# Three small moves in the attention stage: a scatter, the bias preparation and a weight load, and a later split of x

## The chip, the cores and the metric

The kernel runs on one NeuronCore of a Trainium2 chip. The metric is the device time of one execution, in microseconds (us). The kernel before was timed three times: 981.23 us median, 977.92 lowest, 981.32 highest. Engines: TensorE (PE in the rows, PEld for its weight loads), VectorE (DVE), ScalarE (ACT), GpSimd (POOL), SyncE (SP), which only issues transfers.

## The reference

Three things are computed in a row: a delta-rule attention over 768 time steps for 4 x 8 heads of size 48, a dense product chain, and a mixture of 8 experts with one expert for each token.

```
for t in range(768):                        # state: 48 x 48 for each batch and head
    y[t]  = q[t] @ state
    v_old = k_n[t] @ state                  # k_n is k over its length
    state = state + beta[t] * outer(k_n[t], v[t] - v_old)
x = (a * b) @ w3 @ w_out                    # a = x @ w1, b = x @ w2; 3072 tokens, 384 -> 1024 -> 384
logits = x @ w_gate + modality_bias[modality_id]
e_idx, gate = argmax(logits), softmax(logits)[e_idx]
out = gate * (relu(x @ w1[e_idx]) @ w2[e_idx])
```

## The kernel before

The sequence is cut into units: 128 time steps of one of the 4 batches, all 8 heads, 24 units in all. Within a unit a triangular 64 x 64 system for each head and half is inverted by doubling, in five levels. Each level is a relay: TensorE products, ScalarE copies of the result to SBUF (`take_right`, `take_x`), a VectorE mask and transpose (`pick_part`), then the next products.

All engines are programmed by hand as sequences of turns, numbered u = -2 to 30. Turn u holds the inversion of unit u, the state step of unit u - 1 and the preparation of units u + 1 and u + 2. Each turn has six places (`at` 0 to 5) into which pieces of dense work are set, so that TensorE has something to do while the relay goes round. In turns 0 to 5 these pieces fold w3 into w_out (`fold`, 64 products, in eight columns, each from its own part of w3 that SyncE loads with `load_w3`) and split w1 and w2. From turn 6, place 2, on, the pieces belong to groups: a group is 4 units (512 tokens), and has 24 pieces, 16 `up` (x @ w1, x @ w2) and 8 `down`. Group c begins at turn 6 + 4c, place 2. There are 6 groups.

Products in full precision are made from two parts: a rounded upper part and the rest. `split_x` makes them of x: ScalarE copies three slices into the upper part, VectorE subtracts for the lower part, and `up(c, 0)` on TensorE waits for each slice (`x_ready`). Both do so just before a group begins; `group_begun(u, at, ahead)` says how many places ahead.

The first-level work of GpSimd in a turn is, in this order: `first_level(u)` (six instructions on the scores), `square(u + 2)`, `beta_mask(u + 1)`, `beta_keys(u + 1)`, `normalise(u + 2)`. `square` gives the squared keys, which VectorE sums in `sums(u + 2)` (L845). On VectorE `sums` stands in front of `pick_part(u, 1)`, so the relay of the turn stands behind it. `beta_keys` waits for the end of the state step (`y_done`), late in the turn.

The routing of a group is done during the next one: VectorE chooses the expert and computes each token's place (`choose`, `count`, `weigh`, `places`), and GpSimd writes the rows to DRAM with four indirect transfers (`scatter`, L562). The scatters of groups 0, 1 and 2 stand in turns 12, 16 and 20, directly behind `first_level`; those of groups 3 and 4 in turns 24 and 28, where no unit is left to prepare; the last comes at the end. The bias of each token (`modalities`, L981 to L988, seven small VectorE instructions each of which waits for the one before) is prepared once, in turn 4, place 0, in front of `take_rest` and `turn_first` (L904).

The expert stage starts at about 690 us, and the change does not touch it.

```
for at in range(SPLITS):
    piece = piece_of(u - 1, at)
    if piece and piece[0] and piece[1] == RANK:
        scatter(piece[0] - 1)
if live(u + 2):
    square(u + 2)
```

Of the kernel before, what the change touches and what calls it, by code (L numbers as in the profile page):

```python
# [96 lines left out]
def program(nc, a, out):  # L97
# [19 lines left out]
    with top:  # L117
# [165 lines left out]
        def live(u):  # L283
            return 0 <= u < UNITS
# [18 lines left out]
        def fold_turn(i):  # L303

            return next(u for u in range(1, FIRST_GROUP) for at in range(SPLITS) if i in folds_ended(u, at))
# [73 lines left out]
        def _(sp):  # L379
# [32 lines left out]
            def load_w3(i):  # L412

                since(sp, q["w3_in"], 16 * i)
                since(sp, q["w34_done"], i - W_SLOTS + 1)
                sp.dma_start(w3T[:, i % W_SLOTS], a["w3T"][:, :, i * P:(i + 1) * P]).then_inc(q["w3_in"], 16)
# [7 lines left out]
            def turn(u):  # L424
                if live(u + 3):
                    load_k(u + 3)
                for n in range(W_SLOTS, FT):
                    if u == fold_turn(n - W_SLOTS) + 1:
                        load_w3(n)
                    if n in (2 * u - 1, 2 * u):  # L430
                        load_w12(n)
                if live(u) and u:
                    load_v(u)
                if live(u + 2):
                    load_q(u + 2)
                if live(u - 2):
                    send(u - 2)
# [59 lines left out]
        def _(pool):  # L497
# [68 lines left out]
            def turn(u):  # L566
                if live(u):
                    first_level(u)
                for at in range(SPLITS):
                    piece = piece_of(u - 1, at)  # L570
                    if piece and piece[0] and piece[1] == RANK:
                        scatter(piece[0] - 1)
                if live(u + 2):
                    square(u + 2)
                if live(u + 1):
                    beta_mask(u + 1)
                    beta_keys(u + 1)
                if live(u + 2):
                    normalise(u + 2)
# [30 lines left out]
        def _(act):  # L610
# [108 lines left out]
            def dense(u, at):  # L719
                for i in folds_ended(u, at):  # L720
                    take_fold(i)
                for j in splits_of(u, at):
                    split_w(j)
                piece = piece_of(u, at)
                if piece:
                    c, k = piece
                    if k <= 2 * FT and k % 2 == 0:
                        if k:
                            upper_h(c, k // 2 - 1)
                        if k < 2 * FT:  # L730
                            take_a(c, k // 2)
                    if k == EXPS and c:
                        exps(c - 1)
                    if k in ROWS:
                        take_row(c, ROWS.index(k))
                for c in group_begun(u, at, 2):
                    split_x(c)

            def turn(u):
# [100 lines left out]
        def _(dve):  # L840
# [134 lines left out]
                ins.then_inc(q["dve_step"], 1)  # L975
                dve.wait_ge(q["dve_step"], steps[0])

            def modalities():
                dve.wait_ge(q["b_in"], 48)
                v = nc.vector  # L980
                link(v.memset(seen[:], 0.0))  # L981
                low_word = mod_id[:].bitcast(I32)[:, 0:2 * UNITS:2]
                link(v.tensor_copy(mod_is[:, 0], low_word))
                for m in range(2):
                    link(v.tensor_scalar(mod_is[:, 1 + m], mod_is[:, 0], float(m), None, ALU.is_equal))
                    link(v.tensor_tensor(mod_part[:, m], mod_is[:, 1 + m, :, None].to_broadcast([P, UNITS, E]),
                                         mod_row[:, m:m + 1, :].to_broadcast([P, UNITS, E]), ALU.mult))
                link(v.tensor_tensor(mod_bias[:], mod_part[:, 0], mod_part[:, 1], ALU.add))  # L988

            def choose(c):  # L990

# [46 lines left out]
            def dense(u, at):  # L1038
                if u == 0 and at == 5:
                    take_gate()  # L1040
                for i in folds_ended(u, at):
                    take_fold(i)
                for j in splits_of(u, at):
                    split_w(j)
                if u == 4 and at == 0:
                    modalities()
                piece = piece_of(u, at)
                if piece:
                    c, k = piece
                    if c and k == RANK:  # L1050
                        places(c - 1)
                    if k < 2 * FT and k % 2:
                        if k > 1:
                            lower_h(c, k // 2 - 1)
                        multiply(c, k // 2)
                    if k == 2 * FT:
                        lower_h(c, FT - 1)
                    if c and k == CHOOSE:
                        choose(c - 1)
                    if c and k == COUNT:  # L1060
                        count(c - 1)
                    if c and k == WEIGH:
                        weigh(c - 1)
                for c in group_begun(u, at, 1):
                    split_x(c)
# [575 lines left out]
```

## Time and profile before

| what | value |
|---|---|
| timed runs, median (lowest to highest) | 981.23 us (977.92 to 981.32) |
| profiled execution, its own time | 981.22 us |
| span of that execution in the trace | 979.3 us |
| TensorE busy | 890.2 us, 91% |
| VectorE busy | 497.3 us, 51% |
| ScalarE busy | 343.7 us, 35% |
| GpSimd busy | 278.5 us, 28% |
| mean granted TensorE clock | 0.96 |
| chain that ended last, share on TensorE | 78% |

The page's slices show the stages: the turns last until about 605 us, the rest of the dense work until about 680, the experts from about 690. In the slices of the turns TensorE is busy 90% or more in most, with the granted clock at full speed in most of them and a tenth or so lower in some. Busy time says only that a matmul is under way; the waits in front of single instructions say where TensorE stood. The gap between the profiled execution's own time and its span is 1.9 us.

### The profile page before, as it was taken

The numbers are of one execution on the slowest core, as the hardware profiler recorded it, in microseconds if no ns is written. First come the engines' busy times: TensorE is split into PE (matmuls) and PEld (weight loads), VectorE is DVE, ScalarE is ACT, GpSimd is POOL, SyncE is SP. The second block draws the span as 40 slices with busy tenths as digits, with TensorE's granted clock in tenths as the row PEclk, the third lists the DMA queues.
The fourth block names the chain that finished last, engine by engine and source line by source line (L and its number), as shares of the span: only waits on it lengthen the run. The fifth ranks groups of instructions, "written<-read, shape, count | busy, mean of one in ns | idle before, by whom it ended". The sixth has DMA issues, their size and how long they took to land.

```text
span 979.3 us, 29550 instructions
## 1 busy us (share of the span) xinstructions
PE 890.2 (91%) x11972; PEld 742.9 (76%) x11973; DVE 497.3 (51%) x891; ACT 343.7 (35%) x628; POOL 278.5 (28%) x296
## 2 busy tenths in 40 slices
PE   5999889999998999899989999996369999999996
PEld 4766557788776877697768878886259898999985
DVE  2566746666765577547745762233255333333332
ACT  1344334444543454335433532220243222222221
POOL 5345334444433444344434420011001101101010
PEclk9999898999998999999999999998579999999998
DMA  7324221111111111211111010101941111111110
GB/s 240 113 94 129 64 70 37 39 45 37 38 49 51 42 33 46 61 39 38 39 58 32 19 51 10 32 34 45 316 159 44 42 42 41 39 43 44 43 41 21
DMA packets 46570, 60.13 MB, mean 61 GB/s; under 512 B 9192, under 2 KB 39160, under 8 KB 45552
## 3 DMA queue, kind: packets, MB, share of 16 engines
q1 hardware_dynamic: 38640, 42.35, 14.4%
q0 software_dynamic: 3200, 9.56, 2.6%
q10 hardware_dynamic: 4608, 6.46, 2.4%
q8 instruction: 93, 1.52, 0.6%
q14 instruction: 29, 0.24, 0.1%
HBM read 42.26 MB, written 11.77 MB: 55 GB/s over the span
## 4 chain that ended last, share of the span: by engine, by line
PE 78%; DVE 6%; issue 5%; POOL 5%; ACT 2%; DMA 1%; SPq 1%; another core or an unknown queue 1%; ACTq 0%; DVEq 0%; POOLq 0%
PE banks L1422 18%; PE banks L1547 12%; PE banks L1561 11%; PE banks L1440 10%; PE banks L1283 4%; PE banks L1392 4%; PE banks L1350 3%; PE banks L1578 2%; PE banks L1360 2%; PE banks L1243 2%; PE banks L1372 2%; PE banks L1339 1%; DVE corr L879 1%; POOL nm L542 1%; DVE xr L939 1%
## 5 line engine op out<-in xcount | busy, mean ns | idle before, releaser
L1422 PE MATMUL banks<-xr,w12r 128*128 128x512 f32 x864 | 227.5, 411 | 0.0
L1422 PEld LDWEIGHTS banks<-xr,w12r 128*128 128x128 f32 x864 | 160.9, 194 | 36.6 <-issue 0.5
L1547 PE MATMUL banks<-experts,kept 128*128 x486 | 124.8, 412 | 11.0 <-DVE experts L1175 8.5
L1547 PEld LDWEIGHTS banks<-experts,kept 128*128 128x128 f32 x486 | 92.8, 196 | 32.5 <-issue 11.6
L1561 PE MATMUL banks<-experts,kept 128*128 x624 | 114.8, 340 | 0.0
L1440 PE MATMUL banks<-kept,hr 128*128 128x392 f32 x576 | 112.2, 347 | 0.0
L1561 PEld LDWEIGHTS banks<-experts,kept 128*128 128x128 f32 x624 | 107.1, 188 | 0.0
L1440 PEld LDWEIGHTS banks<-kept,hr 128*128 128x128 f32 x576 | 100.9, 188 | 2.0
L592 POOL DMA_INDIRECT out<-ys,xs x26 | 25.6, 984 | 260.9 <-DVE ys L1210 260.9
L530 POOL TENSOR_TENSOR kb<-keys,beta_sb 128x384 f32<-128x384 f32 x24 | 29.1, 1214 | 247.7 <-PE banks L1382 247.7
L628 ACT ACTIVATE inv<-banks 128x512 f16<-128x512 f32 x96 | 57.2, 596 | 97.2 <-PE banks L1283 88.7
L872 DVE TENSOR_TENSOR picked<-inv,masks_sb 128x512 f16<-128x512 f16 x96 | 47.9, 499 | 71.0 <-ACT inv L628 69.7
L634 ACT ACTIVATE inv<-banks 128x512 f16<-128x512 f32 x96 | 56.9, 593 | 51.7 <-PE banks L1286 45.0
L879 DVE STREAM_TRANSPOSE corr<-picked 128x512 f16<-128x512 f16 x96 | 68.3, 711 | 3.3
L826 ACT ACTIVATE kept<-banks 128x512 fp32r<-128x512 f32 x52 | 28.3, 596 | 104.4 <-PE banks L1578 104.4
L1283 PE MATMUL banks<-inv,corr 64*64 64x128 f16 x1152 | 47.8, 226 | 18.0 <-DVE corr L879 17.6
L1392 PE MATMUL banks<-wo_x,w3T 128*128 128x392 f32 x128 | 53.9, 548 | 2.3 <-issue 2.3
L945 DVE TENSOR_TENSOR asb<-asb,banks 128x512 f32<-128x512 f32 x48 | 33.0, 687 | 44.3 <-PE banks L1422 44.3
L562 POOL DMA_INDIRECT sorted_rows<-rows,place x24 | 23.4, 973 | 112.2 <-DVE place L1036 106.2
L1283 PEld LDWEIGHTS banks<-inv,corr 64*64 64x64 f16 x1152 | 37.3, 113 | 19.9 <-DVE corr L879 19.4
L1210 DVE TENSOR_SCALAR ys<-banks,xs 128x384 f32<-128x384 f32 x26 | 16.1, 618 | 71.4 <-PE banks L1561 71.4
L1166 DVE TENSOR_SCALAR hid<-banks 128x512 f32<-128x512 f32 x27 | 18.7, 691 | 63.8 <-PE banks L1547 63.8
(144 smaller groups left out, 1308.1 us busy)
## 6 DMA issues: line engine op xcount, KB each, us to landing
raw<-in_moe_w SPq DMA_DIRECT2D x6, 1536.0 KB, 7.7
kq<-in_qT SPq DMA_DIRECT2D x24, 256.0 KB, 2.7
xs<-sorted_rows ACTq DMA_DIRECT2D x28, 197.0 KB, 2.4
kraw<-in_k SPq DMA_DIRECT2D x24, 192.0 KB, 2.4
vals<-in_v SPq DMA_DIRECT2D x48, 96.0 KB, 2.4
w3T<-in_w3T SPq DMA_DIRECT2D x8, 512.0 KB, 4.5
w<-in_w SPq DMA_DIRECT2D x8, 384.0 KB, 4.6
xT<-yT SPq DMA_DIRECT2D x48, 64.0 KB, 2.1
```

Source lines behind the costliest of these rows:

```text
L628: nc.scalar.activation(inv[:, u % 2, 1].rearrange("p (k g) t -> p k (g t)", k=2), all_pairs(1), ACT.Copy).then_inc(right_taken[level], 1)
L634: nc.scalar.activation(inv[:, u % 2, 0].rearrange("p (k g) t -> p k (g t)", k=2), all_pairs(0), ACT.Copy).then_inc(x_taken[level], 1)
L872: nc.vector.tensor_tensor(picked[:], inv[:, u % 2, 1], masks[:, level - 1:level, :].to_broadcast([P, H, R]), ALU.mult).then_inc(masked[lev ...
L879: nc.vector.transpose(corr[:, u % 2, level % 2].rearrange("p g t -> p (g t)"), picked[:].rearrange("p g t -> p (g t)")).then_inc(part_read ...
L945: nc.vector.tensor_tensor(asb[:, j % 2], asb[:, j % 2], psum[:, UP + 1, :], ALU.mult).then_inc(q["h_made"], 1)
L1283: last = mm(pairs_of(g)[rows_of(x)], part, inv[rows_of(x), u % 2, :, g, :], start=True, stop=True)
L1350: last = mm(told_of(o)[rows_of(x), j, :], xfin[rows_of(x), u % 2, o * HH + j, :], rest[rows_of(x), o * HH + j, :], start=True, stop=True)
L1392: last = mm(psum[:, UP + i % 2, 0:WX], w3T[:, i % W_SLOTS, k, :], wo_x[:, k, :], start=(k == 0), stop=(k == FT - 1))
L1422: last = mm(psum[:, UP + w, :], w12r[:, p, w, k, j * P:(j + 1) * P], xr[:, r, k, :], start=(k == 0 and p == r), stop=(k == KT - 1 and p == 1))
L1440: last = mm(psum[:, UP + t % 2, 0:WX], hr[:, p, j, t * P:(t + 1) * P], w34r[:, r, j, :], start=(j == 0 and p == r), stop=(j == FT - 1 and ...
L1547: last = mm(psum[:, f, :], xsr[:, w, p, k, :], experts[:, bass.ds(slot * (2 * WE) + at, FF // 2)], start=(k == 0 and p == r), stop=(k == K ...
L1561: last = mm(psum[:, 4 + w, 0:DM], hTr[:, p, k, :], experts[:, bass.ds(slot * (2 * WE) + at, DM)], start=(k == 0 and p == r), stop=(k == FT ...
```

## The change

Four edits. The scatter of a turn is set behind `square` and `beta_mask`, in front of `beta_keys`. `modalities` is cut into three parts that stand in turns 2, 3 and 4, place 0. ScalarE's `split_x` moves one place later (`ahead` 1 where it was 2), so it stands in the same place as VectorE's. And SyncE loads a part of w3 in the turn in which its buffer comes free, behind `load_v`, where it did so in the next turn, in front of `load_v`.

```diff
@@ SyncE, turn(u)
                 for n in range(W_SLOTS, FT):
-                    if u == fold_turn(n - W_SLOTS) + 1:
-                        load_w3(n)
                     if n in (2 * u - 1, 2 * u):
                         load_w12(n)
                 if live(u) and u:
                     load_v(u)
+                for n in range(W_SLOTS, FT):
+                    if u == fold_turn(n - W_SLOTS):
+                        load_w3(n)
                 if live(u + 2):
                     load_q(u + 2)
@@ GpSimd, turn(u)
                 if live(u):
                     first_level(u)
+                if live(u + 2):
+                    square(u + 2)
+                if live(u + 1):
+                    beta_mask(u + 1)
                 for at in range(SPLITS):
                     piece = piece_of(u - 1, at)
                     if piece and piece[0] and piece[1] == RANK:
                         scatter(piece[0] - 1)
-                if live(u + 2):
-                    square(u + 2)
                 if live(u + 1):
-                    beta_mask(u + 1)
                     beta_keys(u + 1)
@@ ScalarE, dense(u, at)
-                for c in group_begun(u, at, 2):
+                for c in group_begun(u, at, 1):
                     split_x(c)
@@ VectorE
-            def modalities():
-                dve.wait_ge(q["b_in"], 48)
+            def modalities(part):
                 v = nc.vector
-                link(v.memset(seen[:], 0.0))
-                low_word = mod_id[:].bitcast(I32)[:, 0:2 * UNITS:2]
-                link(v.tensor_copy(mod_is[:, 0], low_word))
-                for m in range(2):
-                    link(v.tensor_scalar(mod_is[:, 1 + m], mod_is[:, 0], float(m), None, ALU.is_equal))
-                    link(v.tensor_tensor(mod_part[:, m], ...))
-                link(v.tensor_tensor(mod_bias[:], mod_part[:, 0], mod_part[:, 1], ALU.add))
+                if part == 0:
+                    dve.wait_ge(q["b_in"], 48)
+                    link(v.memset(seen[:], 0.0))
+                    low_word = mod_id[:].bitcast(I32)[:, 0:2 * UNITS:2]
+                    link(v.tensor_copy(mod_is[:, 0], low_word))
+                    return
+                m = part - 1
+                link(v.tensor_scalar(mod_is[:, 1 + m], mod_is[:, 0], float(m), None, ALU.is_equal))
+                link(v.tensor_tensor(mod_part[:, m], ...))
+                if m == 1:
+                    link(v.tensor_tensor(mod_bias[:], mod_part[:, 0], mod_part[:, 1], ALU.add))
@@ VectorE, dense(u, at)
-                if u == 4 and at == 0:
-                    modalities()
+                if 2 <= u <= 4 and at == 0:
+                    modalities(u - 2)
```

GpSimd's instructions at turn 12, before: `nm`, `inv` and `am` are the first level, `sorted_rows` the scatter, `ksq` the squared keys, `mb` the mask and `kb` the scaled keys.

```order
L549 TENSOR_TENSOR am<-am,planes_sb 128x512
L553 TENSOR_TENSOR nm<-am,nm 128x512
L562 DMA sorted_rows<-rows,place 28800x394 x4
L504 TENSOR_TENSOR ksq<-kraw 128x384
L521 TENSOR_TENSOR mb<-planes_sb,beta_sb 128x512
L530 TENSOR_TENSOR kb<-keys,beta_sb 128x384
L512 TENSOR_TENSOR keys<-kraw,norm 128x8x48
```

The same place in the changed kernel:

```order
L550 TENSOR_TENSOR am<-am,planes_sb 128x512
L554 TENSOR_TENSOR nm<-am,nm 128x512
L505 TENSOR_TENSOR ksq<-kraw 128x384
L522 TENSOR_TENSOR mb<-planes_sb,beta_sb 128x512
L563 DMA sorted_rows<-rows,place 28800x394 x4
L531 TENSOR_TENSOR kb<-keys,beta_sb 128x384
L513 TENSOR_TENSOR keys<-kraw,norm 128x8x48
```

The four transfers have moved past two instructions, and past nothing else; turns 16 and 20 read the same.

ScalarE's instructions at the start of turn 10, where group 1 begins, before: `rows` are the results of group 0's last pieces, `xr` the upper part of x, `inv` the relay's copies (L640 and L645 belong to unit 9, the L628 one to the first level of unit 10), `kq` the turned keys.

```order
L701 ACTIVATE rows<-banks 128x392
L684 ACTIVATE xr<-xT 128x512 x3
L640 ACTIVATE inv<-banks 128x512
L701 ACTIVATE rows<-banks 128x392
L645 ACTIVATE inv<-banks 128x512
L621 ACTIVATE kq<-banks 112x512
L628 ACTIVATE inv<-banks 128x512
```

The same place in the changed kernel:

```order
L703 ACTIVATE rows<-banks 128x392
L642 ACTIVATE inv<-banks 128x512
L703 ACTIVATE rows<-banks 128x392
L686 ACTIVATE xr<-xT 128x512 x3
L647 ACTIVATE inv<-banks 128x512
L623 ACTIVATE kq<-banks 112x512
L630 ACTIVATE inv<-banks 128x512
```

The three copies have moved past one relay copy and past the copy of a result that TensorE has still to finish, and now stand in front of the second relay copy. Turns 14, 18, and 22 read the same; at turn 26 there is no relay, and the copies move past `rows` alone; at turn 6 there is no `rows`, and they move past the relay copy alone.

SyncE's transfers in turns 4 and 5, before: `kraw` and `beta_sb` are the keys of a unit, `w3T` a part of w3, `w` a part of w1 and w2, `vals` the values, `kq` the queries, `xT` the results sent on.

```order
L386 DMA kraw<-in_k 128x384
L387 DMA beta_sb<-in_beta 128x8
L416 DMA w3T<-in_w3T 128x8x128
L422 DMA w<-in_w 128x768
L400 DMA vals<-in_v 64x384 x2
L393 DMA kq<-in_qT 128x512
L409 DMA xT<-yT 128x1x128
L409 DMA xT<-yT 64x1x128 x2
L409 DMA xT<-yT 128x1x128
L386 DMA kraw<-in_k 128x384
L387 DMA beta_sb<-in_beta 128x8
L416 DMA w3T<-in_w3T 128x8x128
```

The same two turns in the changed kernel:

```order
L386 DMA kraw<-in_k 128x384
L387 DMA beta_sb<-in_beta 128x8
L422 DMA w<-in_w 128x768
L400 DMA vals<-in_v 64x384 x2
L416 DMA w3T<-in_w3T 128x8x128
L393 DMA kq<-in_qT 128x512
L409 DMA xT<-yT 128x1x128
L409 DMA xT<-yT 64x1x128 x2
L409 DMA xT<-yT 128x1x128
L386 DMA kraw<-in_k 128x384
L387 DMA beta_sb<-in_beta 128x8
L400 DMA vals<-in_v 64x384 x2
```

The last part of w3, which was loaded in turn 5, is now loaded in turn 4.

## Rows read from the trace of the kernel before

**Rows 1.** Waits of VectorE's L845: us in total, times, longest us.

```profile
DVE norm L845 <- POOL ksq L504: 34.1, 13, 6.8
DVE norm L845 <- issue: 11.7, 2, 5.9
```

**Rows 2.** Timeline, TensorE in turn 12: start, duration, us; in brackets, idle before.

```profile
298.50 1.06 PE L1283 MATMUL banks<-inv,corr 64*64 64x128 f16 x16 [4.68 <-DVE corr L879]
299.49 4.21 PE L1422 MATMUL banks<-xr,w12r 128*128 128x512 f32 x9
```

**Rows 3.** Timeline, VectorE's L898, once a turn: turns 7, 8, 11, 12, 15, 16.

```profile
181.17 0.68 DVE L898 SCALAR_TENSOR_TENSOR xfin<-banks,inv 128x512 f32<-128x512 f32 x1
...
203.87 0.68 DVE L898 SCALAR_TENSOR_TENSOR xfin<-banks,inv 128x512 f32<-128x512 f32 x1
...
274.09 0.69 DVE L898 SCALAR_TENSOR_TENSOR xfin<-banks,inv 128x512 f32<-128x512 f32 x1
...
304.41 0.68 DVE L898 SCALAR_TENSOR_TENSOR xfin<-banks,inv 128x512 f32<-128x512 f32 x1
...
374.73 0.68 DVE L898 SCALAR_TENSOR_TENSOR xfin<-banks,inv 128x512 f32<-128x512 f32 x1
...
404.12 0.68 DVE L898 SCALAR_TENSOR_TENSOR xfin<-banks,inv 128x512 f32<-128x512 f32 x1
```

**Rows 4.** Groups by line, the scatter; timeline, GpSimd's `kb` of turn 12.

```profile
L562 POOL DMA_INDIRECT sorted_rows<-rows,place x24 | 23.4, 973 | 112.2 <-DVE place L1036 106.2 <-issue 6.0
...
310.54 1.74 POOL L530 TENSOR_TENSOR kb<-keys,beta_sb 128x384 f32<-128x384 f32 x1 [13.14 <-PE banks L1382]
```

**Rows 5.** Timeline, turn 24, during the scatter of group 3.

```profile
585.80 0.46 PE L1339 MATMUL banks<-state,kq 48*64 48x48 f32 x13 [1.09 <-issue]
585.85 0.60 ACT L634 ACTIVATE inv<-banks 128x512 f16<-128x512 f32 x1 [6.76 <-remote]
...
586.96 3.91 PE L1422 MATMUL banks<-xr,w12r 128*128 128x512 f32 x9
```

**Rows 6.** Timeline, turn 5, the last part of w3 and its product.

```profile
123.44 0.60 SPq L416 DMA_DIRECT2D w3T<-in_w3T  x1
...
128.42 0.71 DVE L879 STREAM_TRANSPOSE corr<-picked 128x512 f16<-128x512 f16 x1
128.91 0.90 PE L1392 MATMUL banks<-wo_x,w3T 128*128 128x392 f32 x2 [2.29 <-issue]
...
130.61 1.04 PE L1283 MATMUL banks<-inv,corr 64*64 64x128 f16 x16
```

**Rows 7.** Timeline, turn 4, the bias preparation and TensorE behind it.

```profile
97.15 0.07 DVE L981 MEMSET seen<- 128x8 f32 x1
...
99.55 1.01 DVE L985 TENSOR_SCALAR mod_is<-mod_is 128x24 f32<-128x24 f32 x1
...
101.56 1.08 DVE L988 TENSOR_TENSOR mod_bias<-mod_part 128x192 f32<-128x192 f32 x1
...
103.91 0.64 PE L1256 MATMUL banks<-nm,corr 64*64 64x64 f16 x16 [4.51 <-DVE corr L904]
```

**Rows 8.** Timeline, turn 10, the split of x for group 1.

```profile
239.41 1.66 ACT L684 ACTIVATE xr<-xT 128x512 fp32r<-128x512 f32 x3
...
240.76 3.82 DVE L939 TENSOR_TENSOR xr<-xT,xr 128x512 fp32r<-128x512 f32 x3
...
242.22 0.50 ACT L701 ACTIVATE rows<-banks 128x392 f32<-128x392 f32 x1 [0.66 <-PE banks L1440]
...
243.43 2.33 PE L1422 MATMUL banks<-xr,w12r 128*128 128x512 f32 x9
...
246.57 0.64 PE L1283 MATMUL banks<-inv,corr 64*64 64x128 f16 x16 [0.19 <-DVE corr L879]
```

**Rows 9.** Timeline, turn 6, TensorE behind the split for group 0.

```profile
148.59 0.64 PE L1305 MATMUL banks<-inv,corr 64*64 64x64 f16 x16 [2.93 <-ACT inv L640]
```

**Rows 10.** Timeline, turn 26, the split for the last group.

```profile
624.16 1.90 DVE L939 TENSOR_TENSOR xr<-xT,xr 128x512 fp32r<-128x512 f32 x3 [16.46 <-ACT xr L684]
```

More of the change, by code:

```diff
@@ L976, in link @@
                 dve.wait_ge(q["dve_step"], steps[0])
-            def modalities():
-                dve.wait_ge(q["b_in"], 48)
+            def modalities(part):
                 v = nc.vector
-                link(v.memset(seen[:], 0.0))
-                low_word = mod_id[:].bitcast(I32)[:, 0:2 * UNITS:2]
-                link(v.tensor_copy(mod_is[:, 0], low_word))
-                for m in range(2):
-                    link(v.tensor_scalar(mod_is[:, 1 + m], mod_is[:, 0], float(m), None, ALU.is_equal))
-                    link(v.tensor_tensor(mod_part[:, m], mod_is[:, 1 + m, :, None].to_broadcast([P, UNITS, E]),
-                                         mod_row[:, m:m + 1, :].to_broadcast([P, UNITS, E]), ALU.mult))
-                link(v.tensor_tensor(mod_bias[:], mod_part[:, 0], mod_part[:, 1], ALU.add))
+                if part == 0:
[6 more added lines that the diff above has]
+                link(v.tensor_scalar(mod_is[:, 1 + m], mod_is[:, 0], float(m), None, ALU.is_equal))
+                link(v.tensor_tensor(mod_part[:, m], mod_is[:, 1 + m, :, None].to_broadcast([P, UNITS, E]),
+                                     mod_row[:, m:m + 1, :].to_broadcast([P, UNITS, E]), ALU.mult))
+                if m == 1:
+                    link(v.tensor_tensor(mod_bias[:], mod_part[:, 0], mod_part[:, 1], ALU.add))
             def choose(c):
```

## The prediction

> **What bounds the kernel now.** I read the page first: TensorE is busy 91% of the span and the chain that ended last lies mostly on it, so only what TensorE stands waiting for is worth anything. Then the waits by engine and line, for the waits in the turns, then the timeline around the largest, and last the interval between two executions of one VectorE line that comes once a turn (L898), which gives each turn's length.
>
> The reader is to see three things. VectorE's L845 waits for GpSimd's squared keys 13 times, 34.1 us, and two more waits of up to 5.9 us, 11.7 together, stand under "issue" [rows 1]. The large ones lie in turns 12, 16 and 20, where a scatter stands in front of the squaring. In turn 12 TensorE then stands 4.68 us for the transposed mask that VectorE makes behind L845, and the next nine products take 4.21 us, where the same nine take 2.33 elsewhere [rows 2, 8]: the granted clock had fallen to its lower level, 1.2 GHz, behind that idle time. So a wait in this stage costs its own length and up to 1.9 us more for each nine products that follow. Last, turn 12 is 30.32 us long by L898 and turn 16 29.39, while turn 8, which has dense pieces of the same numbers and no scatter, is 22.70 [rows 3].
>
> **The scatter behind squaring and mask.** Nothing is added. By difference with turn 8 a scatter turn has 7.62 and 6.69 us too many [rows 3]; turn 8 also lacks the routing's products and small VectorE work, which stay. By parts, turn 12 loses 4.68 + (4.21 - 2.33) = 6.56 [rows 2, 8]. I take 6.4 for each of three turns, 19.2 us; the ends are 21 (by difference, the third like the second) and 13.5, the bare waits of about 4.5 each. What hides the scatter in its new place is GpSimd's wait for the state step: it stood 13.14 us in front of `kb` in turn 12 [rows 4]. That wait begins about 5 us earlier once mask and squaring go first, and ends about 6.6 earlier as the turn shrinks, so about 11.5 us remain. The four transfers take 4 x 0.97 us with 3 gaps of 6.0 / 21 = 0.29, so 4.8 us [rows 4]. Queued behind are `beta_keys` and `normalise`, for which `changes`, the next unit's transposes and SyncE's key load wait; they start no later. If the cover were gone they would be late by the excess. What is late next in the turn is the usual thing, the squared keys behind six first-level instructions, as in turn 8.
>
> This scatter has not yet run while ScalarE and TensorE were at work with a relay going, but for turn 24. There ScalarE stood 6.76 us in front of a copy whose release the trace can't name, TensorE 1.09 us for nothing that it shows, and nine products took 3.91 us [rows 5]: 1.09 + (3.91 - 2.33) = 2.7 us on TensorE. If the transfers' traffic holds up something that the sequencers need, it can meet the moved scatters too: 0 to 3 x 2.7 = 8.1 us. I take it in one of the three, -2.7.
>
> The Trainium skill speaks against this move: SBUF — State Buffer, "SBUF: two separate sides", says that descriptors of a GpSimd-issued transfer can't be written while VectorE runs a copy or the like in a two-port mode, and gives some 620 ns alone against 3100 ns beside one. The mean of the 24 scatter instructions here is 973 ns [rows 4], so no such starvation shows in them, though in turns 12, 16 and 20 VectorE itself stood idle beside them. By its figure four would take 12.4 us, an estimate, and overrun the cover by about 1 us a turn.
>
> **The third weight loads.** In turn 5 the last part of w3 is issued at 123.44 us, and its product waits until 128.91, 2.29 us under "issue" [rows 6]. Issued a turn earlier, it is there. Then the relay is late next: the transpose ends at 128.42 + 0.71 = 129.13, and L1283 began at 130.61, so 1.5 us are gained at once [rows 6]. Behind it the products ran at the lower clock; if the clock stays up some of 1.9 comes too [rows 2, 8]. Ends 1.3 and 3.3, I take 2.4. The load now stands in front of `load_q` and `send`, which wait for the end of the state step of the same turn anyway; their results are wanted a turn later. No cost.
>
> **The biases in three parts.** In turn 4 the seven instructions last from 97.15 to 101.56 + 1.08 = 102.64, 5.49 us, and TensorE stands 4.51 us for L904, which is behind them [rows 7]. Only the last three stay: 102.64 - 99.55 = 3.09 us, so L904 comes 2.4 us earlier, and 2.1 us of wait remain. That is about as long as the wait in turn 5, behind which the clock fell; if it stays up, up to 1.9 us more. Ends 2.0 and 4.6, I take 3.4. Parts 0 and 1 together are the 2.4 us taken out; they go to turns 2 and 3, where VectorE waits for other things. If the cover were gone they would cost 2.4; I take 0.2.
>
> **ScalarE's split of x one place later.** This is where I expect a loss. In turn 10 ScalarE copies from 239.41 on, while TensorE is busy, and VectorE's three subtractions end at 240.76 + 3.82 = 244.58; L1283 follows at 246.57 with only 0.19 us of wait [rows 8]. The copies now stand behind `rows`, which waits for TensorE's last piece and ends at 242.22 + 0.50 = 242.72. The first copy (1.66 / 3 = 0.55) ends at 243.3, where TensorE's first `up` had begun at 243.43 already. With three subtractions of 3.82 they would end at 247.1, 2.5 us later than now; with 1.90, as at turn 26 where GpSimd is idle, at 245.2, 0.6 later [rows 8, 10]. GpSimd will be at its mask by then, one instruction and not three, so I take 1.4, for turns 10, 14, 18 and 22: 5.6. At turn 26 copy and subtraction are uncovered too, 0.50 + 0.55 + 0.63 = 1.7, I take 1.6. In turn 6 it helps: `inv` no longer waits behind copies that wait for a transfer, and TensorE's 2.93 us there go [rows 9], but x itself comes no earlier. Ends 0 and 2.9, I take 1.0. Sum -6.2; ends -13 (2.5 in five groups) and -1.
>
> The Trainium skill has the rule for the two lengths: in SBUF — State Buffer, "Who interferes with whom", a VectorE instruction with two SBUF inputs and a GpSimd one that reads SBUF shut each other out for a whole instruction. By that rule the trace's 3.82 against 1.90 is 1.9 us of GpSimd's, and with the mask alone in the way the delay would be nearer 1.6 than 2.5.
>
> **The sum.** 19.2 - 2.7 + 2.4 + 3.4 - 0.2 - 6.2 = 15.9. The profiled execution took 981.22, which is the median of the timed runs within 0.01 us, so 981.2 - 15.9 = 965.3 us.
>
> **The rivals.** First, the relay's slack swallows the later split and nothing holds up the scatter: the sum is then 19.2 + 2.4 + 3.4 + 1.0 - 0.2 - 1.6 = 24.2, 957 us. For it speaks that ScalarE had finished its copies long before they were needed; against it that L1283 had 0.19 us of slack [rows 8]. Chance 0.17.
>
> Second, the hold-up of turn 24 comes in all three scatter turns (another -5.4), and in the groups' first turns the wait lowers the clock in two of five (-3.8): 15.9 - 9.2 = 6.7, 974.5 us. For it speaks that the trace shows both effects once; against it that the waits at the split come in pieces of under a microsecond. Chance 0.2.
>
> Third, another wait takes the place of the one for the scatter: once squaring is early, the mask of unit u or the first-level work is late, and of 6.4 us a turn only half is won, 9.6 less: 975 us. Against it stands turn 8, which has them all and is 22.70 long. Chance 0.06.
>
> Fourth, on the other side: the split at the head of each group. If in each of five groups TensorE stands the whole 2.5 us, and two nines of products then run at the lower clock (3.8), each group loses 6.3, 31.5 in all; with 22.3 us of gains by the rest (19.2 - 2.7 + 2.4 + 3.4), less 0.2 and plus 1.0, that ends at 981.2 + 31.5 - 23.1 = 989.6 us, slower. It decides from 23.1 / 5 = 4.6 us for each group. Only turn 6 and the scatter turns show such losses, behind one long wait. Chance 0.04. That two of these together leave the time as it is has 0.03.
>
> **How the numbers follow.** The forecast has 0.5 (its own range 960 to 970), the rivals 0.17, 0.2, 0.06 and 0.04, no change 0.03. Half a per cent, 4.9 us, is what a measurement can tell from no change. Faster by more: 0.5 + 0.17 + 0.2 + 0.06 = 0.93; within: 0.03; slower 0.04. The range reaches to the first rival's time and to the second and third's: 955 to 975.
>
> **What the profile after would show.** Right on the scatter: L898 of turns 12, 16 and 20 some 23 to 24 us behind that of the turn before, no wait of L845 over 3 us, the scatter instructions between `mb` and `kb`, and `kb` still waiting for TensorE. Right on w3: no wait in front of L1392 in turn 5. Right on the biases: one wait of about 2 us in turn 4 instead of 4.51. Right on the split: ScalarE's copies start about 3 us later in turns 10 to 22, waits of TensorE at the first `up`, L1283 about 1.4 us later against the turn's start, and those turns as much longer by L898. The prediction is wrong if turns 12, 16 and 20 stay above 27 us, or if turns 10, 14, 18 and 22 are as short as before or 3 us longer.

## The result: 4 us gained, not 16

| kernel | runs | median (lowest to highest), us | against before, 95% interval |
|---|---|---|---|
| before | 9 | 980.06 (977.76 to 982.21) | |
| changed | 9 | 975.98 (973.75 to 977.19) | 0.9954 [0.9940, 0.9969] |

The forecast was 965.3 us, 955 to 975. The time fell by 4.1 us and ended above the range. The profiled execution of the changed kernel has a span of 971.9 us (979.3 before). Its line numbers differ by a few: the transposed mask is L881 (was L879), the relay's product L1288 (L1283), `up` L1427 (L1422), the scatter L563 (L562), `xfin` L900 (L898).

The length of a turn, from one `xfin` to the next, tells where the time went. These figures are differences of such rows; "with pauses" is an experiment below (m3), which lacks the later split.

| turns | before | changed | with pauses |
|---|---|---|---|
| 4 and 5 (biases, w3) | 48.46 | 41.23 | 41.25 |
| 6 | 24.13 | 23.53 | 23.60 |
| 8 (nothing of the change) | 22.70 | 22.70 | 22.70 |
| 10, 14, 18 (split), each | 23.65 to 23.67 | 24.75 to 24.77 | 23.66 to 23.69 |
| 12 and 13 (scatter) | 53.07 | 50.76 | 45.80 |
| 16 and 17 (scatter) | 52.05 | 50.58 | 45.80 |
| 20 and 21 (scatter) | 51.95 | 52.01 | 45.80 |
| from `xfin` of turn 24 to the end | 382.2 | 384.8 | 381.5 |

The timeline of VectorE's `xfin` in the changed kernel, turns 7, 8, 11, 12, 15 and 16, answers to [rows 3]:

```profile
173.04 0.68 DVE L900 SCALAR_TENSOR_TENSOR xfin<-banks,inv 128x512 f32<-128x512 f32 x1
...
195.74 0.68 DVE L900 SCALAR_TENSOR_TENSOR xfin<-banks,inv 128x512 f32<-128x512 f32 x1
...
267.05 0.68 DVE L900 SCALAR_TENSOR_TENSOR xfin<-banks,inv 128x512 f32<-128x512 f32 x1
...
294.05 0.68 DVE L900 SCALAR_TENSOR_TENSOR xfin<-banks,inv 128x512 f32<-128x512 f32 x1
...
366.50 0.68 DVE L900 SCALAR_TENSOR_TENSOR xfin<-banks,inv 128x512 f32<-128x512 f32 x1
...
393.44 0.68 DVE L900 SCALAR_TENSOR_TENSOR xfin<-banks,inv 128x512 f32<-128x512 f32 x1
```

Turn 12 is 27.00 us long, not the 23 to 24 that the forecast wanted. The view of waits says what came in place of the wait for the squared keys [rows 1] (us in total, times, longest):

```profile
DVE norm L847 <- POOL ksq L505: 30.3, 15, 6.6
...
ACT inv L630 <- remote: 13.1, 3, 4.4
...
DVE corr L893 <- remote: 8.9, 3, 3.4
```

Two waits that turns 12, 16 and 20 did not have before, three times each, "remote": a release that the profile can't name. The timeline of turn 12 shows them, first GpSimd, then VectorE, ScalarE and TensorE:

```profile
284.12 1.04 POOL L522 TENSOR_TENSOR mb<-planes_sb,beta_sb 128x512 f32<-128x512 f32 x1
285.33 1.14 POOL L563 DMA_INDIRECT sorted_rows<-rows,place  x1 [0.17 <-issue]
286.78 0.96 POOL L563 DMA_INDIRECT sorted_rows<-rows,place  x1 [0.30 <-issue]
288.05 0.96 POOL L563 DMA_INDIRECT sorted_rows<-rows,place  x1 [0.30 <-issue]
289.31 0.96 POOL L563 DMA_INDIRECT sorted_rows<-rows,place  x1 [0.30 <-issue]
...
288.91 0.69 DVE L893 SCALAR_TENSOR_TENSOR corr<-banks,planes_sb 128x512 f16<-128x512 f32 x1 [2.72 <-remote]
...
291.15 0.60 ACT L630 ACTIVATE inv<-banks 128x512 f16<-128x512 f32 x1 [4.38 <-remote]
...
286.07 0.69 PE L1321 MATMUL banks<-inv,nm 64*64 64x64 f16 x32
286.60 0.61 PE L1288 MATMUL banks<-inv,corr 64*64 64x128 f16 x16
287.34 2.21 PE L1427 MATMUL banks<-xr,w12r 128*128 128x512 f32 x9
289.65 0.37 PE L1331 MATMUL banks<-inv,corr 64*64 64x64 f16 x11
291.04 0.27 PE L1331 MATMUL banks<-inv,corr 64*64 64x64 f16 x5 [1.01 <-issue]
293.01 0.86 PE L1288 MATMUL banks<-inv,corr 64*64 64x128 f16 x16 [1.70 <-DVE corr L881]
293.80 3.67 PE L1427 MATMUL banks<-xr,w12r 128*128 128x512 f32 x9
```

TensorE ended L1321 at 286.76 and L1288 at 287.21. VectorE (L893), which reads the first, starts at 288.91; ScalarE (L630), which reads the second, at 291.15, 3.9 us late and 0.9 us behind the last of the four transfers. TensorE then stands 1.01 us for nothing shown and 1.70 us for the relay, and nine products take 3.67 us where nine take 2.33. The stretches of that time confirm the lower clock (busy time of TensorE, its weight loads, VectorE, ScalarE and GpSimd, then granted clock, DMA share and GB/s):

```profile
286.00:293.00 7.00, 4.06 (x74) 3.17 (x73) 2.06 (x5) 1.68 (x3) 3.36 (x4) 1.00 0.32 118
293.00:297.00 4.00, 3.99 (x24) 3.20 (x25) 2.77 (x5) 1.60 (x3) 0.00 (x0) 0.57 0.00 0
```

It is the hold-up of turn 24 [rows 5], now in every scatter turn. Turns 16 and 20 read the same (ScalarE 4.32 and 4.41 us).

The split, turn 10, answers to [rows 8]; ScalarE, VectorE, TensorE:

```profile
234.48 1.66 ACT L686 ACTIVATE xr<-xT 128x512 fp32r<-128x512 f32 x3
...
235.13 2.74 DVE L941 TENSOR_TENSOR xr<-xT,xr 128x512 fp32r<-128x512 f32 x3 [2.43 <-ACT xr L686]
...
236.82 2.29 PE L1427 MATMUL banks<-xr,w12r 128*128 128x512 f32 x9 [1.45 <-DVE xr L941]
239.04 0.69 PE L1321 MATMUL banks<-inv,nm 64*64 64x64 f16 x32
239.56 0.61 PE L1288 MATMUL banks<-inv,corr 64*64 64x128 f16 x16
```

TensorE waits 1.45 us at the group's first product, and no more at the relay; the turn is 1.1 us longer. Turn 26 has 1.92 us there, where the kernel before has no wait, and the clock falls to 0.57 (after [rows 10]):

```profile
616.28 1.90 DVE L941 TENSOR_TENSOR xr<-xT,xr 128x512 fp32r<-128x512 f32 x3 [18.60 <-ACT xr L686]
...
617.12 9.12 PE L1427 MATMUL banks<-xr,w12r 128*128 128x512 f32 x32 [1.92 <-DVE xr L941]
...
617.00:621.00 4.00, 3.88 (x10) 3.13 (x11) 1.17 (x2) 0.31 (x2) 0.00 (x0) 0.57 0.09 34
```

The biases, turn 4, after [rows 7]: the last three instructions take 2.3 us together, and TensorE's wait fell from 4.51 to 1.30 us. In turn 5 no product waits for w3 any more [rows 6]; the first relay product waits 1.29 us.

```profile
97.82 1.31 DVE L993 TENSOR_TENSOR mod_bias<-mod_part 128x192 f32<-128x192 f32 x1
...
100.40 0.44 PE L1261 MATMUL banks<-nm,corr 64*64 64x64 f16 x16 [1.30 <-DVE corr L906]
...
124.25 0.63 PE L1288 MATMUL banks<-inv,corr 64*64 64x128 f16 x16 [1.29 <-DVE corr L881]
```

### The profile page after: what moved, and what is told of

It reads as the page before. It is cut to its first block, busy times and chain, and to the rows that moved or that the text cites. A ratio compares the mean times of both kernels' runs of the same rounds, so it can differ in the third digit from the quotient of the medians.

```text
span 971.9 us, 29550 instructions
## 1 busy us (share of the span) xinstructions
PE 888.7 (91%) x11972; PEld 741.6 (76%) x11973; DVE 490.3 (50%) x891; ACT 343.2 (35%) x628; POOL 274.4 (28%) x296
## 3 DMA queue, kind: packets, MB, share of 16 engines
q0 software_dynamic: 3200, 9.56, 2.6%
HBM read 42.26 MB, written 11.77 MB: 56 GB/s over the span
## 4 chain that ended last, share of the span: by engine, by line
PE 80%; DVE 5%; POOL 5%; issue 3%; ACT 3%; another core or an unknown queue 1%; DMA 1%; SPq 1%; ACTq 0%; DVEq 0%; POOLq 0%
PE banks L1427 19%; PE banks L1552 12%; PE banks L1445 11%; PE banks L1566 11%; PE banks L1288 4%; PE banks L1397 3%; PE banks L1355 3%; PE banks L1583 2%; PE banks L1365 2%; PE banks L1248 2%; PE banks L1377 2%; POOL nm L543 1%; PE banks L1344 1%; POOL inv L547 1%
## 5 line engine op out<-in xcount | busy, mean ns | idle before, releaser
L1427 PE MATMUL banks<-xr,w12r 128*128 128x512 f32 x864 | 227.9, 412 | 7.6 <-DVE xr L941 7.5
L1427 PEld LDWEIGHTS banks<-xr,w12r 128*128 128x128 f32 x864 | 161.0, 194 | 45.5 <-issue 9.5
L630 ACT ACTIVATE inv<-banks 128x512 f16<-128x512 f32 x96 | 57.2, 596 | 79.0 <-PE banks L1288 63.1
L881 DVE STREAM_TRANSPOSE corr<-picked 128x512 f16<-128x512 f16 x96 | 68.3, 711 | 3.3
L1288 PE MATMUL banks<-inv,corr 64*64 64x128 f16 x1152 | 47.5, 224 | 11.1 <-DVE corr L881 10.4
L563 POOL DMA_INDIRECT sorted_rows<-rows,place x24 | 23.4, 974 | 114.2 <-DVE place L1041 108.2
L1397 PE MATMUL banks<-wo_x,w3T 128*128 128x392 f32 x128 | 51.5, 529 | 0.0
L1171 DVE TENSOR_SCALAR hid<-banks 128x512 f32<-128x512 f32 x27 | 18.6, 691 | 63.6 <-PE banks L1552 63.6
L804 ACT ACTIVATE hid<-banks 128x512 f32<-128x512 f32 x27 | 16.1, 598 | 92.5 <-PE banks L1552 92.5
```

What stands on the lines that cost most here:

```text
L630: nc.scalar.activation(inv[:, u % 2, 1].rearrange("p (k g) t -> p k (g t)", k=2), all_pairs(1), ACT.Copy).then_inc(right_taken[level], 1)
L881: nc.vector.transpose(corr[:, u % 2, level % 2].rearrange("p g t -> p (g t)"), picked[:].rearrange("p g t -> p (g t)")).then_inc(part_read ...
L1288: last = mm(pairs_of(g)[rows_of(x)], part, inv[rows_of(x), u % 2, :, g, :], start=True, stop=True)
L1397: last = mm(psum[:, UP + i % 2, 0:WX], w3T[:, i % W_SLOTS, k, :], wo_x[:, k, :], start=(k == 0), stop=(k == FT - 1))
L1427: last = mm(psum[:, UP + w, :], w12r[:, p, w, k, j * P:(j + 1) * P], xr[:, r, k, :], start=(k == 0 and p == r), stop=(k == KT - 1 and p == 1))
```

## Experiments: the four edits apart

Four kernels, timed together beside the kernel before (979.92 us, 13 runs).

**e1: the scatter moved, nothing else.**

```diff
+                if live(u + 2):
+                    square(u + 2)
+                if live(u + 1):
+                    beta_mask(u + 1)
                 for at in range(SPLITS):
                     ...
                         scatter(piece[0] - 1)
```

> The kernel before with only the scatter moved behind square and beta_mask. Theory H (the new place has its own cost: while the four scatter transfers are issued beside the running relay, ScalarE and VectorE get their releases 2 to 4 us late, in all three turns): turns 12, 16 and 20 about 27 us, the following turns up to 1 to 2 us longer, the whole 3 to 5 us faster than before, ratio about 0.996, and the same hold-up visible (ScalarE's L628 released about 4.4 us late, 'remote'). Theory L (the scatter move is worth its 16 to 19 us and the later split of x or the other edits eat it): turns 12, 16 and 20 about 23.5 us, ratio about 0.982.

Measured 972.66 us (4 runs), 0.9926 [0.9910, 0.9943]: 7.3 us, more than the 3 to 5 of theory H, and turns 12, 16 and 20 of 27.02, 26.99 and 26.98 us with ScalarE's remote wait three times. The edit alone has both its gain and the hold-up, as theory H has it.

**e2: the changed kernel with the scatter put back behind `first_level`.**

> The changed kernel with the scatter put back in front of square; biases, w3 loads and split of x as changed. Theory H: biases and w3 give 7 us, the later split costs 6, so about 1 us faster than before (ratio 0.998 to 1.000), turns 12, 16, 20 again 29 to 30 us. Theory L: 10 us or more slower than before (ratio 1.010 or more).

Measured 980.85 us (10 runs), 1.0015 [1.0000, 1.0030]; turns 12, 16 and 20 again 30.30, 29.22 and 30.09. The other three edits together are worth nothing.

**e3: the changed kernel with ScalarE's split back (`group_begun(u, at, 2)`).**

> The changed kernel with ScalarE's split of x back at its old place (two places ahead). Theory H: the split costs 6 us (turns 10, 14, 18, 22 about 1 us each, turn 26 about 2), so about 969 to 970 us, ratio about 0.989, no wait of TensorE for VectorE's subtraction in front of the first up. Theory L: about 960 us, ratio 0.980.

Measured 966.30 us (4 runs), 0.9865 [0.9849, 0.9882], below the 969 to 970 expected. So the later split costs 9.7 us in the changed kernel by the medians, and 7.7 by the spans of the two profiled executions (971.9 and 964.2). Turn 10 is 23.66 again, and 381.4 us follow turn 24's `xfin` instead of 384.8; in turn 26 no wait and no lower clock.

**e4: before with the biases and the w3 loads only.**

> The kernel before with only the biases in three parts and the earlier w3 loads. Both theories: turn 4 20.7 us where it was 25.3, turn 5 20.5 where it was 23.1, together 7 us faster, ratio about 0.993; my prediction gave these two 5.6 us. If under 5 us come out, the 7 us that the turns show are given back later.

Measured 974.04 us (4 runs), 0.9936 [0.9918, 0.9954]: 5.9 us for the two, where 7 were expected. From e4 to e2 the split costs 6.8 us; from e4 to e3 the scatter brings 7.7.

## Experiments: what holds the releases

All are built on e3. Three put extra transfers into turns 9, 13, 17 and 21, which have no scatter. They were run once each, and are read by their turns.

```diff
+                if u in (9, 13, 17, 21):
+                    ...
+                    for t in range(B):
+                        nc.gpsimd.indirect_dma_start(spare[:, :],
+                            bass.IndirectOffsetOnAxis(ap=token[:, t:t + 1].bitcast(U32), axis=0),
+                            planes[:].rearrange("p c t -> p (c t)"), None)
```

> The kernel without the later split (e3) with four extra transfers of GpSimd in each of turns 9, 13, 17 and 21, in the scatter's place: rows of 384 values of the mask planes to a spare array, each to its token's place. They carry about the bytes of a scatter and are made as it is. If a scatter by itself holds the releases (theory D or T), these turns grow by 3 to 4.5 us each (turn 9 from 22.7 to about 26 to 27, turn 13 from 23.6 to about 27), and the wait of ScalarE's take_right on a remote release comes 6 or 7 times instead of 3. If it were something of turns 12, 16 and 20 alone (what TensorE or VectorE do there), the turns with the extra transfers stay within 0.3 us and only beta_keys comes later.

> As the kernel with the extra rows (p1), but with an upper bound of 0 on the row numbers, so that GpSimd goes through the same four instructions and nearly no row is written. Theory D (GpSimd's work of making the transfers' descriptors holds the releases): the turns grow as in p1, by 3 to 4.5 us. Theory T (the rows' traffic by the DMA engines does): they stay within 0.5 us of the kernel without them (22.7, 23.6).

> The kernel without the later split (e3), in which SyncE moves four blocks of 128 x 384 values to a spare array in turns 9, 13, 17 and 21, at the place at which the mask of the turn is ready: the same bytes as in p1, issued by SyncE. Theory T (traffic): these turns grow by 2 us or more. Theory D (GpSimd's making of descriptors): they stay within 0.5 us of 22.7 and 23.6, and no wait on a remote release of 2 us or more stands in them.

p2 has `bounds_check=0, oob_is_err=False` in place of the last argument; p3 has four `sp.dma_start(spare[t * P:(t + 1) * P, :], ...)`. Turn 9 and the one behind it:

| kernel | turn 9 | turn 10 | both against e3 |
|---|---|---|---|
| e3 | 22.69 | 23.66 | |
| p1, rows written by GpSimd | 25.73 | 25.50 | +4.9 |
| p2, the same instructions, no rows | 25.83 | 26.69 | +6.2 |
| p3, the same bytes by SyncE | 22.69 | 23.66 | 0.0 |

GpSimd's queue, from the queue tables of e3, p1 and p2 (packets, MB, share), shows that p2 moved next to no data of its own (9.58 MB against 9.56 and 12.71), though it has as many packets as p1 (4224):

```profile
q0 software_dynamic: 3200, 9.56, 2.6%
```
```profile
q0 software_dynamic: 4224, 12.71, 3.4%
```
```profile
q0 software_dynamic: 4224, 9.58, 2.6%
```

The stretch of turn 9 in which the transfers run, in p1, p2 and p3 (columns as above), says the same: 98, 1 and 197 GB/s. The page's line on HBM counts 14.91 MB written for p2 as for p1 (11.77 in e3), so that p2's rows stayed unwritten rests on these two views.

```profile
215.00:219.00 4.00, 4.00 (x64) 3.43 (x63) 1.32 (x3) 0.50 (x1) 3.07 (x3) 1.00 0.26 98
```
```profile
215.00:219.00 4.00, 4.00 (x65) 3.55 (x63) 1.34 (x3) 0.50 (x1) 3.22 (x4) 1.00 0.02 1
```
```profile
215.00:219.00 4.00, 4.00 (x66) 3.66 (x64) 3.12 (x5) 1.58 (x3) 0.29 (x1) 1.00 0.54 197
```

And p2's turn 9, where no routing, no scatter and no moved instruction is near, looks like turn 12 of the changed kernel (GpSimd, ScalarE, VectorE):

```profile
215.35 1.15 POOL L581 DMA_INDIRECT spare<-planes_sb,token_sb  x1 [0.17 <-issue]
...
219.36 0.98 POOL L581 DMA_INDIRECT spare<-planes_sb,token_sb  x1 [0.30 <-issue]
...
221.04 0.60 ACT L640 ACTIVATE inv<-banks 128x512 f16<-128x512 f32 x1 [4.70 <-remote]
...
218.83 0.69 DVE L903 SCALAR_TENSOR_TENSOR corr<-banks,planes_sb 128x512 f16<-128x512 f32 x1 [2.62 <-remote]
```

So the bytes are not it (theory T, the rows' traffic, falls). The row of GpSimd's four transfer instructions is enough. Since p2 has p1's number of packets, no run parts GpSimd's issuing from the handling of its nearly empty packets.

**m3: the four transfers of turns 12, 16 and 20 spaced over the relay.**

```diff
                 for t in range(B):
+                    if u is not None and t:
+                        pool.wait_ge(x_taken[t + 1], u + 1)
+                        alone(pool)
                     nc.gpsimd.indirect_dma_start(
```

> The kernel without the later split (e3), in which the second, third and fourth transfer of the scatter in turns 12, 16 and 20 each wait for one more level of the relay (TensorE's reading of level 2, 3 and 4 of the same unit), so that no two stand back to back. Theory D by total: each transfer of about 1 us still holds what falls in it, the turns stay at 26.5 to 27.5 us, and the time stays within 2 us of e3's 966. Rival (the hold-up needs a row of transfers back to back, a queue that runs full): the turns fall to 24 to 25 us and the time to 957 to 961. A cost beside it: beta_keys comes 10 us later and may be waited for by the state step, which would give 970 or more.

Measured 952.40 us (4 runs; before beside it 978.67), 0.9739 [0.9709, 0.9770], better than the rival's own range. There are still four instructions, none shorter than before and two longer (1.29 and 1.87 us), but they stand apart; in turn 12 no engine of the relay has a remote wait:

```profile
284.40 1.15 POOL L566 DMA_INDIRECT sorted_rows<-rows,place  x1 [0.18 <-issue]
288.24 1.29 POOL L566 DMA_INDIRECT sorted_rows<-rows,place  x1 [2.69 <-ACT inv L639]
291.60 0.96 POOL L566 DMA_INDIRECT sorted_rows<-rows,place  x1 [2.06 <-ACT inv L639]
295.30 1.87 POOL L566 DMA_INDIRECT sorted_rows<-rows,place  x1 [2.75 <-PE banks L1390]
297.20 0.84 POOL L531 TENSOR_TENSOR kb<-keys,beta_sb 128x384 f32<-128x384 f32 x1
...
286.32 0.60 ACT L633 ACTIVATE inv<-banks 128x512 f16<-128x512 f32 x1 [0.48 <-PE banks L1291]
```

`kb` follows the last transfer at once, at 297.20; the turns are 23.14 and 22.66 us long, so the feared cost didn't come.

**a1: the changed kernel, all four edits, with the same spacing.**

> The changed kernel itself, with its four edits, and the transfers spaced over the relay's levels in turns 12, 16 and 20. If the hold-up is what was lacking of the prediction's sum, its turns 12, 16 and 20 are 23.1 to 24 us instead of 27.0, and the time falls by 11 to 14 us, from 976 to 962 to 965. If something else of the change had eaten the gain, it stays above 968.

Measured 960.02 us (4 runs; before 979.81), 0.9796 [0.9772, 0.9819], somewhat below the 962 to 965 expected. The three pairs of scatter turns are 45.80 us each. The hold-up had taken 16.0 us of the changed kernel.

**p4 and p5: how many in a row, and how long a pause.** On m3, run once each and read by their turns. p4 issues one extra transfer in turn 9, two in 13, three in 17, four in 21. p5 issues four each time, with one to four writes between two of them:

```diff
+                        for n in range(m + 1 if t < B - 1 else 0):
+                            since(pool, q["idled"], ...)
+                            nc.gpsimd.memset(idle[:], 0.0).then_inc(q["idled"], 1)
```

> The spaced kernel (m3) with extra transfers back to back in the scatter's place: one in turn 9, two in 13, three in 17, four in 21. Without them these turns take 22.7, 22.7, 22.7 and 22.7 us and the ones behind them 23.7, 23.7, 23.7 and 23.4. If every transfer holds a release that falls in it, the turns grow by steps of 0.5 to 1 us a transfer. If it is a row of transfers that holds them until its end, one and two cost under 0.5 us, three 1 to 2, four 3.1 with 1.9 to 2.5 us behind it, as in the kernels with the extra rows.

> The spaced kernel (m3) with four extra transfers in turns 9, 13, 17 and 21, and small writes of GpSimd to a buffer of its own between two of them: one in turn 9, two in 13, three in 17, four in 21. If a release gets through in any gap of the row of transfers, a turn costs 0.5 us or less from the first gap that is long enough, and the turns fall from 25.8 us towards 22.7 with the number of writes. If GpSimd's own work does not open a gap (only a real wait does), all four turns cost about 3 us and more, and the row ends later by the writes.

The turn and the one behind it, against m3:

| turns | p4: in a row | cost | p5: pause between two | cost |
|---|---|---|---|---|
| 9, 10 | 1 | 0.0 | 0.44 us | +0.8 |
| 13, 14 | 2 | +0.45 | 0.76 us | 0.0 |
| 17, 18 | 3 | +1.9 | 1.07 us | 0.0 |
| 21, 22 | 4 | +4.8 | 1.39 us | 0.0 |

The cost is not so much for a transfer: it grows with the length of the row. That the numbers stand in different turns doesn't make the steps: p1, with four in each of them, has pairs of 51.2, 51.8, 51.7 and 51.4 us. And a pause of 0.76 us instead of 0.30 ends the cost. It does not end every late release: in turn 17, with 1.07 us, `xfin` starts at 407.57, 0.8 us behind the end of its product, and the next turn is shorter by as much. Turn 13 of p5 on GpSimd:

```profile
308.75 1.01 POOL L586 DMA_INDIRECT spare<-planes_sb,token_sb  x1 [0.15 <-issue]
309.77 0.59 POOL L592 MEMSET idle_sb<- 128x192 f32 x2
310.52 0.96 POOL L586 DMA_INDIRECT spare<-planes_sb,token_sb  x1 [0.16 <-issue]
```

**m4: two, a wait for a level of the relay, two.**

> The kernel without the later split (e3), in which turns 12, 16 and 20 issue two transfers, wait for one later level of the relay, and issue the other two. By the kernel with one to four extra transfers, two back to back cost 0.3 to 0.45 us a turn: turns 12, 16 and 20 are 23.1 to 23.7 us, and the time is 952 to 955, at most 2 us over m3. If the hold-up were a matter of every transfer, or of four in a turn however spaced, they are 25 or more.

Measured 956.72 us (4 runs; before 980.13), 0.9766 [0.9749, 0.9782]: turns 12 and 13 are 47.33 us, 1.5 over m3. The two pairs cost more than p4's one pair said (0.45 each), and turn 12 (24.20) and the time are past what was expected. A pair is not harmless. In turn 12 VectorE starts 1.4 us behind the end of TensorE's product (288.44 against 287.00), though the profile names TensorE as the releaser: a held release doesn't always show as "remote".

**m5 and m7: the hold-up of turn 24 taken away too.** m5 adds to m3 such waits in turn 24 (for the relay's last two levels and the state step). m7 is e3 with two small writes between two transfers of every scatter, and no wait for anyone.

> The spaced kernel (m3), in which the second, third and fourth transfer of the scatter in turn 24 as well wait, for three later steps of the same turn (the relay's levels 4 and 5, and the end of the state step). Expected from the hold-up that m3 still shows in turn 24 (ScalarE 5.3 us on a remote release, TensorE 1.5 us inside the scores and 1.4 us more for nine matmuls at the lower clock): 2.5 to 3.5 us less than m3, 949 to 950.5. Rival (a clock window elsewhere takes its place, or the routing of the group comes late at the next one): within 1 us of 952.4.

> The kernel without the later split (e3), in which GpSimd makes two small writes of 128 x 192 to a buffer of its own between two transfers of every scatter, and waits for nobody. The row takes 2 us longer. If the pause between the transfers is all that is needed, turns 12, 16 and 20 are 23.1 to 23.5 us as in the kernel with waits (m3), ScalarE's long waits on a remote release are gone in turn 24 as well, and the time is 949 to 953. If m3 was faster because its transfers fell in other places of the relay, these turns stay at 25 or more and the time at 958 or more.

m5: 949.40 us (4 runs; before 979.81), 0.9692 [0.9668, 0.9717], turn 24 of 21.20 us where m3 has 24.48. m7: 949.56 us (4 runs; before 980.13), 0.9696 [0.9680, 0.9712], turns 12, 16 and 20 of 23.26, 23.14 and 23.14, turn 24 of 21.86, no remote wait left. Both beat the kernel before by 3% and the changed one by 26 us; which of the two is better the runs don't tell. m7 also answers what m3 left open: the place of the transfers in the relay doesn't matter, the pause does.

## Why the prediction was wrong, step by step

**The step that failed** is this one: "0 to 3 x 2.7 = 8.1 us. I take it in one of the three, -2.7." The hold-up was seen in the trace of before and named, but its count and its size were both too small. It was counted once and came in three turns of three, and each took 4.8 to 4.9 us (e3's pairs of 50.64, 50.68 and 50.68 against m3's 45.80), 14.6 in all, 16.0 with the later split beside it. The bound of 8.1 was no bound: it took from turn 24 only TensorE's idle time within the scores and the slower products, and not the relay that ran late there, nor the turn behind (turn 24 itself falls by 3.3 us, from 24.48 in m3 to 21.20 in m5). In turns 12, 16 and 20 the scatter turn itself is 3.8 to 3.9 us longer and the next 1.0 to 1.1 (turn 13: 23.63 in e3, 22.66 in m3). "In one of the three" rested on no row: the one scatter of the trace with a moving relay beside it showed the hold-up, and the scatters of turns 12, 16 and 20 had stood beside idle engines. The second rival, with a chance of 0.2, had the hold-up in all three turns, and its time, 974.5, is 1.5 us from the measured. That it came so near is in part luck: its 8.1 us for the hold-up are half of what was lost, and its 10.0 for the split (6.2 and 3.8) is more than any of the measured 6.8 to 9.7. The third rival's 975 is nearer still, by a mechanism that didn't come.

**The rest of the sum held.** Without its 2.7 for the hold-up the forecast's gain is 18.6 us; the changed kernel without the hold-up (a1) gains 19.8.

**The scatter's own term was right.** Without the hold-up (before against m3) the three pairs of turns fall from 157.07 to 137.40 us, 19.7; the forecast had 19.2. In the old place the hold-up could cost little: the transfers ran from 290.61 to 295.54, and VectorE stood waiting for the squared keys until 296.44, with ScalarE waiting behind it until 299.60. The move took them out from under that wait and into the transfers' way. This is read from the rows of before; no run put the pauses into the old place.

```profile
296.44 0.55 DVE L845 TENSOR_REDUCE norm<-ksq 128x8 f32<-128x384 f32 x1 [6.03 <-POOL ksq L504]
```

The cover was right too: in m7, without the hold-up, 11.1 us lie between the end of the mask and `kb` in turn 12, where 11.5 were worked out. In the changed kernel, whose turn the hold-up makes longer, `kb` waited 10.87 us even behind the scatter. m7 first, then the changed kernel:

```profile
283.02 1.04 POOL L523 TENSOR_TENSOR mb<-planes_sb,beta_sb 128x512 f32<-128x512 f32 x1
...
295.13 1.73 POOL L532 TENSOR_TENSOR kb<-keys,beta_sb 128x384 f32<-128x384 f32 x1 [4.60 <-PE banks L1391]
```
```profile
301.15 1.73 POOL L531 TENSOR_TENSOR kb<-keys,beta_sb 128x384 f32<-128x384 f32 x1 [10.87 <-PE banks L1387]
```

**Biases and w3** were forecast at 3.4 - 0.2 + 2.4 = 5.6 together; e4 measured 5.9. By turns it is 4.6 in turn 4, the upper end, since the wait fell to 1.30 us and not to 2.1 and the clock stayed up behind it, and 2.6 in turn 5; e4's turn 6 gives 0.7 back (24.84 against 24.13). Turns 2 and 3 are as long as before, so the 0.2 was not owed. No run has one of the two without the other; that turn 4 is the biases' and turn 5 the loads' is read from the waits.

**The split** was forecast at -6.2; it measured -6.8 (e4 to e2), -7.6 (m3 to a1) and -9.7 (e3 to changed). Turns 10, 14 and 18 lose 1.1 each and turn 22 0.7, not 1.4. The three subtractions took 2.74 us, between 1.90 and 3.82. The Trainium skill's rule (SBUF — State Buffer, "Who interferes with whom": a VectorE instruction with two SBUF inputs and a GpSimd one that reads SBUF shut each other out for a whole instruction) agrees: one GpSimd instruction, the mask, ran beside them, from 235.08 to 236.12. Mis-sized is the last group: 1.6 was taken, and 3.4 us are lost behind turn 24 (384.8 against e3's 381.4). The missing part is the clock, which fell behind the wait of 1.92 us. Turns 6, 10, 14, 18 and 22 and the last group make up 7.1 us between the two profiled executions; where the rest of the 9.7 lies is not shown. In turn 6 TensorE's wait of about 2.8 us (e3) fell to 0.69 as said, but two more waits of 0.35 and 0.49 us follow and the next nine products take 4.40 us where e3 has 3.29, so the turn is only 0.3 shorter, not 1.0.

**The third and fourth rival** didn't come: with pauses turns 12, 16 and 20 are 23.14 us long, 0.4 over turn 8, so no other wait of the turn took the place, and no group lost 4.6 us by the split.

## What to carry to other kernels

When work is moved out from under a wait, look at what that wait was hiding on the other engines, too; the one place in the trace where the same work already runs without the cover gives the price. It has to be counted to the end of the next turn, and taken for every place, not for one of them. Four transfers of GpSimd in a row beside a relay of small steps between TensorE, ScalarE and VectorE cost 4.9 us here, and two small writes of GpSimd between them made that nothing (p5, m7). A remote wait of some us beside a row of indirect transfers is the mark to look for; the surer one is an engine that starts a microsecond or more behind the end of the product it waits for.

## What the runs showed of the hardware

The prediction suspected the transfers' traffic; the runs show something else. While GpSimd issued four indirect transfers 0.30 us apart, VectorE started 2.1 to 2.9 us and ScalarE 3.6 to 4.1 us behind the end of the TensorE products that they waited for (turns 12, 16 and 20 of the changed kernel, turn 9 of p1 and p2; the waits themselves, up to 3.4 and 4.7 us, began earlier), and TensorE itself stood up to 1.0 us in the middle of a run of matmuls. It needs neither the rows (p2) nor the bytes (p3 moved the same amount and its turns 9 and 10 are as long as e3's), and it needs a row of them: one cost nothing, four 4.8 us, four with 0.76 us between them nothing. What holds the releases in such a row was not shown; the number of packets of a transfer was not varied.

The Trainium skill (SBUF — State Buffer, "SBUF: two separate sides") gives some 3100 ns for a GpSimd-issued transfer beside a copy of VectorE in a two-port mode. No run here shows it: beside the transfers of turn 12 VectorE ran no copy. The 24 scatter instructions of the changed kernel take 974 ns in the mean, where they took 973 [rows 4]. The price was on the other engines.
